# Attention and two MLPs on one core: first tile's exponentials in PSUM, its sums on TensorE, other order of passes

## What was changed

In the setup, the rests of the keys and values go from VectorE to GpSimd, except the last keys' rest, and v is rounded from a full copy in SBUF. Tile 0's exponentials are written to four PSUM banks in place of SBUF. Its sums come from two matmuls with a matrix of ones per chunk, and one transpose replaces the GpSimd adds and the reduction over squares. The product for `mix` runs after the fourth of the six `attend` steps. GpSimd scales the weights in four pieces, and two of its four `up_lo` pieces move behind that. Three weight loads are issued from SyncE's queue, no longer from ScalarE's. In the loop, a product's second pass is now lo weight by hi operand, and the pass that reads the rest comes last, behind a wait of its own; the chains for maxima and sums are cut into three parts, placed at three steps.

```diff
-    SUMS_AT = 6
-    MAX_AT = 11
-    FIRST_SUMS_AT = 9
+    SUMS_AT = (5, 6, 7)
+    MAX_AT = (11, 12, 13)
+    FIRST_SUMS_AT = 6
+    MIX_BEHIND = 3
...
+        exp0_banks = (ps_h[:, 0, :], ps_h[:, 1, :], ps_s[:], ps_h[:, 2, :])
+
+        def exponential_of(u, c):
+            return exp0_banks[c % len(exp0_banks)] if first(u) else s_sb[:, c, :]
...
+            def keys_values_lo(c):                                    # GpSimd
+                if c < KC - 1:
+                    pool.wait_ge(kv_hi, 4 * c + 3)
+                    nc.gpsimd.tensor_tensor(k_lo[:, cols(c)], k_full[:, c % 2, :], f32(k_hi[:, cols(c)]),
+                                            ALU.subtract).then_inc(k_lo_made, 1)
+                pool.wait_ge(kv_hi, 4 * c + 4)
+                nc.gpsimd.tensor_tensor(v_lo[:, c, :], v_full[:, c % 2, :], f32(v_hi[:, c, :]),
+                                        ALU.subtract).then_inc(v_lo_made, 1)
...
+            pool.wait_ge(wide0_made, 1)
+            first_up_lo(0)
+            first_up_lo(1)
             pool.wait_ge(w_in[1], DMA)
             pool.wait_ge(alpha_made, 1)
-            scale_rows(w_raw[1], alpha_sb, down_full).then_inc(w_scaled, 1)
-            pool.wait_ge(w_scaled, 1)
-            scale_rows(w_raw[1], one_less, w_raw[1]).then_inc(w_scaled, 1)
-            sum_exponentials(0)
+            pool.wait_ge(v_lo_made, KC)
+            for i in range(PIECES):
+                scale_rows(w_raw[1], alpha_sb, down_full, i).then_inc(w_scaled, 1)
+            for i in range(PIECES):
+                pool.wait_ge(w_scaled, i + 1)
+                scale_rows(w_raw[1], one_less, w_raw[1], i).then_inc(w_scaled, 1)
+            first_up_lo(2)
+            first_up_lo(3)
...
-                nc.scalar.activation(scores_of(u, c), scores_of(u, c), ACT.Exp).then_inc(exp_done, 1)
+                nc.scalar.activation(exponential_of(u, c), scores_of(u, c), ACT.Exp).then_inc(exp_done, 1)
...
+            def first_inverse():                                      # VectorE
+                dve.wait_ge(sums0_made, KC)
+                nc.vector.transpose(squares[0:SQ, :], ps_y2[0:SQ, :]).then_inc(sum_steps, 1)
+                dve.wait_ge(sum_steps, 1)
+                nc.vector.tensor_scalar(denom[:], squares[0:SQ, :].rearrange("p (c j) -> p c j", j=SQ)[:, :, 0], EPS, None,
+                                        ALU.add).then_inc(denom_done, 1)
+                dve.wait_ge(denom_done, 1)
                 nc.vector.reciprocal(lines_inv[:, 0:STRIPS], denom[:]).then_inc(inv_done, 1)
...
                 if i < LAG:
                     relu_lo(0, i)
+                    token_max(0, i)
...
+            def passes_hi(out, w_hi_ap, w_lo_ap, m_hi_ap, start):      # TensorE
+                nc.tensor.matmul(out, w_hi_ap, m_hi_ap, start=start, stop=False)
+                nc.tensor.matmul(out, w_lo_ap, m_hi_ap, start=False, stop=False)
+
+            def pass_lo(out, w_hi_ap, m_lo_ap, stop):
+                return nc.tensor.matmul(out, w_hi_ap, m_lo_ap, start=False, stop=stop)
...
+                passes_hi(out, down_hi[m][:, cols(f)], down_lo[m][:, cols(f)], g_hi[:, f % RING, :], f == 0)
                 pe.wait_ge(g_split, t * UPS + (m * CH + f + 1))
-                step = passes((ps_y1, ps_y2)[m][:], down_hi[m][:, cols(f)], down_lo[m][:, cols(f)],
-                              g_hi[:, f % RING, :], g_lo[:, f % RING, :], f == 0, f == CH - 1)
+                step = pass_lo(out, down_hi[m][:, cols(f)], g_lo[:, f % RING, :], f == CH - 1)
...
             for c in range(KC):
                 attend(0, c)
-
-            pe.wait_ge(w_in[2], DMA)
-            pe.wait_ge(w_scaled, 1)
-            pe.wait_ge(scores_out, KC)
-            for j in range(CH):
-                step = nc.tensor.matmul(mix_ps, w_in1T_sb[:, cols(j)], down_full[:, cols(j)],
-                                        start=(j == 0), stop=(j == CH - 1))
-            step.then_inc(mix_mul, 1)
+                nc.tensor.matmul(ps_y2[0:SQ, :], ones[:], a_hi[:, c % A_RING, :], start=(c == 0), stop=False)
+                step = nc.tensor.matmul(ps_y2[0:SQ, :], ones[:], a_lo[:, c % A_RING, :], start=False, stop=(c == KC - 1))
+                step.then_inc(sums0_made, 1)
+                if c == MIX_BEHIND:
+                    pe.wait_ge(w_in[2], DMA)
+                    pe.wait_ge(w_scaled, PIECES)
+                    for j in range(CH):
+                        step = nc.tensor.matmul(mix_ps, w_in1T_sb[:, cols(j)], down_full[:, cols(j)],
+                                                start=(j == 0), stop=(j == CH - 1))
+                    step.then_inc(mix_mul, 1)
```

More of the change, by code:

```diff
@@ L128, in attention_mlp_kernel @@
         k_full = down_full[:, 0:2 * P].rearrange("p (r k) -> p r k", r=2)
+        v_full = down_full[:, 2 * P:4 * P].rearrange("p (r k) -> p r k", r=2)
+        ones = sb("ones", [P, SQ], F32R)
         alpha_sb = sb("alpha_sb", [P, CH])
@@ L170, in attention_mlp_kernel @@
         kv_hi = sem("kv_hi")
-        kv_lo = sem("kv_lo")
+        k_lo_made = sem("k_lo_made")
+        last_k_lo_made = sem("last_k_lo_made")
+        v_lo_made = sem("v_lo_made")
+        ones_made = sem("ones_made")
+        sums0_made = sem("sums0_made")
         alpha_made = sem("alpha_made")
@@ L301, in _ @@
             sp.dma_start(w_raw[1][:], w_out1).then_inc(w_in[1], DMA)
+            sp.dma_start(w_in1T_sb, w_in1T).then_inc(w_in[2], DMA)
+            sp.wait_ge(pooled_made, KV_CHUNKS)
+            sp.dma_start(w_raw2[:, 0:FF], w_in2).then_inc(w_in[3], DMA)
+            sp.dma_start(w_raw2[:, FF:2 * FF], w_out2).then_inc(w_in[4], DMA)
             load_queries(2)
@@ L324, in _, with scale_rows, first_up_lo @@
                                     pattern=[[-1, P]], channel_multiplier=1).then_inc(ident_made, 1)
-            def scale_rows(src, factors, dst):
-                src, dst = (w[:].rearrange("p (j c) -> p j c", j=CH) for w in (src, dst))
-                by = factors[:].rearrange("p (j o) -> p j o", o=1).broadcast_to([P, CH, C])
+            def keys_values_lo(c):
[6 more added lines that the diff above has]
+                                        ALU.subtract).then_inc(v_lo_made, 1)
+            def scale_rows(src, factors, dst, i):
+                chunks = CH // PIECES
+                src, dst = (w[:, piece(i)].rearrange("p (j c) -> p j c", j=chunks) for w in (src, dst))
+                by = factors[:, i * chunks:(i + 1) * chunks].rearrange("p (j o) -> p j o", o=1).broadcast_to(
+                    [P, chunks, C])
                 return nc.gpsimd.tensor_tensor(dst, src, by, ALU.mult)
+            def first_up_lo(i):
+                pool.wait_ge(w_hi, i + 1)
+                nc.gpsimd.tensor_tensor(up_lo[0][:, piece(i)], w_raw[0][:, piece(i)], f32(up_hi[0][:, piece(i)]),
+                                        ALU.subtract).then_inc(up0_lo_made, 1)
             def queries_lo(u):
@@ L340, in subtract_max, with sum_exponentials @@
                         diff_done, 1)
-            def sum_exponentials(u):
+            def sum_exponentials(b):
                 for c in range(1, KC):
-                    pool.wait_ge(exp_done, u * KC + (c + 1))
+                    pool.wait_ge(exp_done, b * KC + (KC + c + 1))
                     if c > 1:
[L346 to L353, removed]
+                        pool.wait_ge(exp_sum_done, b * (KC - 1) + (c - 1))
+                    elif not first(b):
+                        pool.wait_ge(sum_steps, b * STEPS + 1)
+                    nc.gpsimd.tensor_tensor(exp_sum[:], (s_sb[:, 0, :] if c == 1 else exp_sum[:]), s_sb[:, c, :],
                                             ALU.add).then_inc(exp_sum_done, 1)
@@ L365, in _ @@
             nc.gpsimd.memset(lines_inv[:], 0.0).then_inc(lines_cleared, 1)
+            nc.gpsimd.memset(f32(ones[:]), 1.0).then_inc(ones_made, 1)
+            keys_values_lo(0)
             pool.wait_ge(q_hi_made, 1)
             nc.gpsimd.tensor_tensor(q0_lo[:], q0_raw[:], f32(q0_hi[:]), ALU.subtract).then_inc(q_split, 1)
+            keys_values_lo(1)
             queries_lo(1)
[L369 to L372, removed]
+            for c in range(2, KC):
+                keys_values_lo(c)
+            pool.wait_ge(wide0_made, 1)
+            first_up_lo(0)
+            first_up_lo(1)
             pool.wait_ge(w_in[1], DMA)
             pool.wait_ge(alpha_made, 1)
-            scale_rows(w_raw[1], alpha_sb, down_full).then_inc(w_scaled, 1)
-            pool.wait_ge(w_scaled, 1)
-            scale_rows(w_raw[1], one_less, w_raw[1]).then_inc(w_scaled, 1)
-            sum_exponentials(0)
+            pool.wait_ge(v_lo_made, KC)
[6 more added lines that the diff above has]
+            first_up_lo(3)
             subtract_max(0)
@@ L383, in _ @@
             second_lo(1)
-            sum_exponentials(1)
+            sum_exponentials(0)
             with pool.Fori(1, TILES - 2) as t:
@@ L387, in _ @@
                 queries_lo(t + 2)
-                sum_exponentials(t + 1)
```

(128 more changed lines are left out.)

27 lines of the change are left out of this document (12 added, 15 removed).

## The computation

```python
kv_pool = kv.reshape(B, H // 4, 4, W // 4, 4, C).mean(axis=(2, 4))   # kv: (1, 384, 32, 128)
k = v = kv_pool.reshape(B, -1, C) @ w_sr                             # 768 keys
s = C ** -0.5 * (q @ k.transpose(0, 2, 1))                           # q: (1, 12288, 128)
a = np.exp(s - s.max(-1, keepdims=True))
x = (a / (a.sum(-1, keepdims=True) + 1e-09)) @ v
h = x @ w_in1                                                        # 128 -> 2048
x = (np.maximum(h, 0) + alpha * np.minimum(h, 0)) @ w_out1           # 2048 -> 128
h = x @ w_in2
out = (h / (1 + np.exp(-1.702 * h))) @ w_out2
```

## The kernel as it stood

| | before |
|---|---|
| median of three runs | 1328.65 us |
| profiled execution, its own time | 1329.05 us |
| its span | 1327.2 us |
| TensorE busy | 1288.1 us (97%), 5608 matmuls |
| VectorE busy | 992.1 us (75%) |
| ScalarE busy | 909.8 us (69%) |
| GpSimd busy | 409.5 us (31%) |
| chain that ended last | PE 86%, DVE 10%, ACT 3% |

### One profiled run, no edit

How to read it: one execution, slowest core, us unless ns; L and a number is a source line. 1 busy time by engine, 2 the same in 40 slices (tenths; PEclk the granted TensorE clock), 3 DMA queues, 4 the chain that set the end, 5 groups by cost and what they waited for, 6 DMA issues and landing times.

```text
span 1327.2 us, 18973 instructions
## 1 busy us (share of the span) xinstructions
PE 1288.1 (97%) x5608; PEld 1046.1 (79%) x5608; DVE 992.1 (75%) x1759; ACT 909.8 (69%) x1570; POOL 409.5 (31%) x305
## 2 busy tenths in 40 slices
PE   5689999999999999999999999999999999999998
PEld 3478888888888888888888888888888888888886
DVE  6997867768678677687786776877867768778665
ACT  3567667776776667767766677677666776776665
POOL 1773142241331422413314224133042241340400
PEclk9799999999999999999999999999999999999999
DMA  8201000000010000000100000000001000000000
GB/s 283 100 17 32 9 24 24 14 26 20 12 32 8 24 24 16 24 24 8 32 8 24 26 14 24 24 8 32 9 22 29 10 24 24 8 24 12 13 16 8
DMA packets 17935, 36.81 MB, mean 28 GB/s; under 512 B 3456, under 2 KB 3584, under 8 KB 17280
## 3 DMA queue, kind: packets, MB, share of 16 engines
q1 hardware_dynamic: 17488, 33.47, 7.8%
q10 hardware_dynamic: 432, 3.15, 0.6%
HBM read 30.22 MB, written 6.39 MB: 28 GB/s over the span
## 4 chain that ended last, share of the span: by engine, by line
PE 86%; DVE 10%; ACT 3%; issue 1%; DMA 1%; SPq 0%; POOL 0%; DVEq 0%; ACTq 0%
PE ps_y L713 13%; PE ps_y L714 12%; PE ps_y L715 12%; PE ps_h L761 12%; PE ps_h L762 12%; PE ps_h L758 11%; PE ps_x L713 2%; DVE g_lo L616 2%; PE ps_x L715 2%; PE ps_x L714 2%; PE ps_s L713 2%; PE ps_s L715 2%; PE ps_s L714 2%; DVE parts_max L562 1%; DVE pooled L560 1%; ACT g_full L440 1%
## 5 line engine op out<-in xcount | busy, mean ns | idle before, releaser
L606 DVE SCALAR_TENSOR_TENSOR g_lo<-ps_h,g_hi 128x512 fp32r<-128x512 f32 x384 | 262.8, 690 | 207.3 <-ACT g_hi L436 204.8
L339 POOL TENSOR_TENSOR s_sb<-s_sb,max_sb 128x512 f32<-128x512 f32 x138 | 174.5, 1301 | 655.2 <-DMA max_sb<-max_row 655.2
L440 ACT ACTIVATE g_full<-ps_h 128x512 f32<-128x512 f32 x384 | 229.7, 599 | 192.5 <-PE ps_h L762 181.5
L436 ACT ACTIVATE g_hi<-ps_h 128x512 fp32r<-128x512 f32 x384 | 227.1, 596 | 157.6 <-PE ps_h L762 157.1
L713 PE MATMUL ps_y<-g_hi,down_hi 128*128 128x512 f32 x768 | 302.1, 393 | 6.1 <-DVE g_lo L606 2.9
L714 PE MATMUL ps_y<-g_lo,down_hi 128*128 128x512 f32 x768 | 299.2, 390 | 0.0
L715 PE MATMUL ps_y<-g_hi,down_lo 128*128 128x512 f32 x768 | 299.1, 389 | 0.0
L616 DVE TENSOR_TENSOR g_lo<-g_full,g_hi 128x512 fp32r<-128x512 f32 x384 | 260.0, 688 | 38.3 <-ACT g_hi L444 31.7
L713 PEld LDWEIGHTS ps_y<-g_hi,down_hi 128*128 128x128 f32 x768 | 144.1, 188 | 46.6 <-DVE g_lo L616 12.4
L353 POOL TENSOR_TENSOR exp_sum<-exp_sum,s_sb 128x512 f32<-128x512 f32 x92 | 140.2, 1524 | 91.9 <-ACT s_sb L426 91.4
L715 PEld LDWEIGHTS ps_y<-g_hi,down_lo 128*128 128x128 f32 x768 | 144.2, 188 | 30.4
(11 more groups left out here) (142 smaller groups left out, 1714.4 us busy)
## 6 DMA issues: line engine op xcount, KB each, us to landing
kv_raw<-kvT SPq DMA_DIRECT2D x12, 512.0 KB, 5.5
inv_sb<-inv_row SPq DMA_DIRECT2D x24, 256.0 KB, 3.0
outT<-out_sb SPq DMA_DIRECT2D x24, 256.0 KB, 2.0
q_raw<-qT SPq DMA_DIRECT2D x23, 256.0 KB, 2.7
max_sb<-max_row SPq DMA_DIRECT2D x23, 256.0 KB, 3.1
w_raw<-w_in SPq DMA_DIRECT2D x1, 1024.0 KB, 8.0
w_raw<-w_out SPq DMA_DIRECT2D x1, 1024.0 KB, 9.9
g_full<-w_in1T ACTq DMA_DIRECT2D x1, 1024.0 KB, 5.2
```

The source lines that it names most:

```text
L339: nc.gpsimd.tensor_tensor(s_sb[:, c, :], s_sb[:, c, :], max_sb[:], ALU.subtract).then_inc(diff_done, 1)
L436: nc.scalar.activation(g_hi[:, f % RING, :], ps_h[:, f % RING, :], ACT.Relu).then_inc(act_done, 1)
L440: nc.scalar.activation(g_full[:, f % RING, :], ps_h[:, f % RING, :], ACT.Gelu_apprx_sigmoid).then_inc(act_done, 1)
L606: nc.vector.scalar_tensor_tensor(g_lo[:, f % RING, :], ps_h[:, f % RING, :], 0.0, f32(g_hi[:, f % RING, :]), ALU.max, ALU.subtract).then_i ...
```

## Measured

Run time went down by 1.2%.

The changed kernel takes 1314.45 us (median of four runs, 1313.01 to 1315.38) against 1329.99 us for the kernel before (four runs, 1327.99 to 1331.89). The ratio is 0.9882, with a 95% interval from 0.9863 to 0.9902: 15.5 us less.

What follows compares the result with a forecast made beforehand. TensorE was taken to bound the loop, VectorE the setup before the change and TensorE after it. Savings of 2 + 6 + 3 + 1 = 12 us, less 1 us for the later maximum, gave 1317.5 us, between 1311 and 1324.

Steps and rivals of the forecast that it cites:

- the loop can give back only its small waits: Loop: passes unchanged in a steady tile, waits mostly at the second MLP's first product; 0.1 us a tile, 2 us in all.
- Rests from PSUM at 0.68 us in place of up to 3.50 us, the first up product about 6 us sooner: Setup: with exponentials in PSUM, VectorE no longer bounds; up starts at about 52 us instead of 58 us, 6 us saved.
- 3 us from the shorter chain for the sums: Tile 0: the chain for the sums of exponentials, which made TensorE wait 2.9 us, becomes short; 3 us saved.
- 1 us more in tile 0: The split chains and the earlier hi passes may save 1 us more.
- 1 us off for the later maximum: 1 us taken off the gain: a first maximum now comes later relative to tile 0's exponentials.
- The strongest way to end slower: TensorE at half clock through attend, sums and mix, ScalarE stalled in tile 0: 6 us added, no gain, 1334 us; slower 0.03.

## Review

### Why the prediction was right, and which steps were not

The range held the time, 1314.45 us against 1317.5 us predicted, but in part by luck: two terms were wrong in opposite directions. The loop gave 12.1 us where 2 us were forecast. Tile 0, up to tile 1's division, was to give 3 us and lost 2.5 us. With the chain for tile 1's maxima put early the kernel took 1308.62 us, which is below the range.

**The main cause of the measured outcome is the loop, not the setup.** A tile fell from 53.0 to 52.44 us, which is 12.1 of the 16.0 us of span that the profiled executions differ by. With the order of the passes changed alone, in the kernel before, the time fell from 1329.44 to 1316.39 us; with the new setup alone, old order and whole chains in the loop, it was 1329.73 us. In the old order the second pass of a product read the rest, and a `down` product waited for it ahead of its first pass. In the new order both passes by the hi operand run first, 0.45 us of work during which VectorE can finish the rest. Cutting the chains for maxima and sums, alone, gave most of the same (52.54 us a tile, 1321.8 us), because the one large loss of each tile, 0.41 us at its end, was a rest held up by a 2.5 us chain on VectorE. Either cure removes nearly all of it.

**The step that failed: "the loop can give back only its small waits", put at 0.1 us a tile, 2 us in all.** The measured gain is 0.56 us a tile, 12.1 us. The mechanism, a product waiting for a rest, was right, but the size was read from busy time, 49.87 of 50 us, and from one wait. Passes have a modelled length of 0.39 us in the trace and start 0.227 us apart, so a gap of 0.52 us between two starts shows as 0.13 us idle, and the slow start behind it (0.34 us) as none. The count held the answer: 231 passes at 0.227 us are 52.4 us, and a tile took 53.0 us.

**Rests from PSUM at 0.68 us in place of up to 3.50 us, the first up product about 6 us sooner: right.** A rest took 0.69 us beside GpSimd, before 3.50 us, and the first up product came at 52.28 us, before at 58.05 us. In the other four kernels with the new setup it came at 53.4 to 54.6 us, so the usual gain is nearer 4 us. How much of it the PSUM banks brought, and how much GpSimd's smaller pieces and the other edits, was not measured. The granted clock from 40 to 50 us rose from 0.50 to 0.81, with 54 matmuls there and not 9.

**3 us from the shorter chain for the sums, and 1 us more in tile 0: the wait went, the gain did not show.** The chain on VectorE took 1.4 us in place of 6.2 us, and TensorE's wait of 2.9 us behind it is gone. But tile 0's first MLP became only 0.7 us shorter, 27.25 us in place of 27.94 us. By the starts of its passes TensorE lost 0.8 us ahead of the one at 60.79 us, where a rest came late behind the parts of the chain for tile 1's maxima, and some 0.3 us from 67.3 to 68.3 us, after ScalarE had waited 2.75 us for the first difference of tile 1's scores. With that chain made early and whole the first MLP took 25.0 us, 2.9 us less than before. So the 3 us were there, and the late maxima took most of them.

**1 us off for the later maximum: far too small.** Its cost was seen, and its size was not. The maxima of tile 1 are made between the rests of tile 0's weights, so GpSimd subtracts them 2.2 us later than before, in a tile that starts 5.8 us sooner; 1 us was put on this. With this chain whole and ahead of x's rest the kernel took 1308.62 us, 5.8 us less than as changed. In the profiled executions tile 0's first MLP was 2.2 us shorter and the stretch between the two divisions 3.6 us. Part of it is the collision that the delay brings about: GpSimd's sums of exponentials then run beside the second MLP's casts. With those sums cut to 32 of 512 queries the kernel took 2.4 us less, a size near the spread of the runs, and the casts beside them took 0.47 us in place of 1.5 us. How the rest splits between ScalarE's wait and GpSimd's other work there was not measured.

**The strongest way to end slower, the clock at half through all of attend and ScalarE held up by the late maximum: the first half did not come, the second did.** The attend passes began at 39.0 us, at first 0.43 us apart or more; from 43.9 to 52.0 us the granted clock was 1.00, and the passes of one product were mostly 0.23 to 0.25 us apart. ScalarE did wait 2.75 us, and with the new setup alone, in the old order and with whole chains, the kernel gained nothing.

### What to carry to other kernels

Where a product is split into passes, put those that need only what is ready first and the one that needs the late operand last, with a wait of its own: it costs no pass and hides a lateness up to the time of the passes ahead of it, 0.45 us here. In a loop bound by one engine, count its instructions times their spacing and compare that with the period; busy time and waits hide gaps that are shorter than an instruction's modelled length. When a stage is made shorter, look at what the next one needs from engines off the path: here their work did not move with it, and cost 5.8 us until one chain was put earlier.

### What the runs showed of the hardware

A VectorE cast from SBUF to SBUF took 0.42 us alone and 1.5 us beside GpSimd's tensor operations, and a rest of two SBUF operands 0.69 and up to 1.7 us. In the setup of the kernel before, beside one GpSimd operation of 4 us, such a rest took 3.50 us; beside pieces of 1 us, in the changed kernel, an operation of two SBUF operands took 1.15 and 1.34 us. A rest with one operand in PSUM stayed at 0.69 us.

A wait can cost more than its length. TensorE idled for some 3 us in tile 0 in three kernels. In the profiled execution of the kernel before, its passes came 0.23 us apart from the second one behind the wait on. With the new order alone they were 0.43 us apart from 79.2 to 82.2 us, and with the cut chains alone from 79.1 to 84.2 us, with a mean granted clock of 0.77 in the window from 80 to 90 us. Such passes run at the lower of the two levels, 1.2 GHz in place of 2.4. At 0.2 us more a pass this cost about 1.4 and 2.6 us, estimated from 7 and 13 such passes. Why the clock held in one of the three was not found out.

It may not have held in every execution of the kernel before. Of its 20 executions measured beside the experiments, six had a mean granted clock of 0.991 and took 1331.25 to 1331.74 us; the other 14 had 0.992 to 0.994 and took 1328.44 to 1330.32 us. No trace shows where in the six the clock was lower. All executions of the five kernels with the new setup, which have no wait of 3 us in tile 0 and less of the setup at half clock, had 0.997 or more.
